# Layer 0 weights split ahead of the feed-forward tiles by TensorE and ScalarE, and decay totals kept in PSUM

**Profiler page.** The page is one execution under the profiler, slowest core; times in us unless marked ns, Lnnn a source line. Parts: engine busy times, 40 slices in busy tenths (PEclk is TensorE's granted clock), DMA queues, the critical chain, the costliest instruction groups (busy, mean ns, idle before and its releaser), DMA issues.

```text
span 1061.6 us, 23791 instructions
## 1 busy us (share of the span) xinstructions
PE 952.6 (90%) x8864; PEld 769.6 (72%) x8864; DVE 621.8 (59%) x1055; ACT 498.3 (47%) x1397; POOL 262.6 (25%) x174
## 2 busy tenths in 40 slices
PE   0254798789999999999999999999999999999998
PEld 0143576567877877787788888888888888888887
DVE  7996768588687879768863433334343343433432
ACT  1254455565656566565756545544233232332322
POOL 7662545273251533425100002340000000000000
PEclk9999999999999999999999999999999999999999
DMA  6524352434334223432410121231001010010000
GB/s 212 142 60 90 90 139 66 117 70 121 83 92 117 60 84 74 121 76 74 107 26 9 58 82 45 90 119 53 7 1 60 0 59 0 0 59 0 30 1 30
DMA packets 66631, 72.31 MB, mean 68 GB/s; under 512 B 32608, under 2 KB 47328, under 8 KB 65120
## 3 DMA queue, kind: packets, MB, share of 16 engines
q1 hardware_dynamic: 52672, 59.01, 19.9%
q10 hardware_dynamic: 13856, 11.89, 4.0%
HBM read 55.93 MB, written 14.94 MB: 67 GB/s over the span
## 4 chain that ended last, share of the span: by engine, by line
PE 74%; DVE 15%; issue 4%; DMA 4%; ACT 3%; ACTq 0%; DVEq 0%; SPq 0%
PE acc_ps L884 12%; PE h_ps L866 11%; PE h_ps L868 11%; PE h_ps L867 11%; PE acc_ps L886 11%; PE acc_ps L888 11%; DVE rk L492 7%; DVE totals L477 3%; DMA stage<-wt_dram 3%; PE a_ps L799 3%; DVE coef L439 1%; PE y_ps L839 1%; PE y_ps L844 1%; PE a_ps L809 1%; PE a_ps L823 1%
## 5 line engine op out<-in xcount | busy, mean ns | idle before, releaser
L866 PE MATMUL h_ps<-x_hi,win_hi 128*128 128x512 f32 x576 | 227.3, 395 | 24.1 <-DVE x_lo L535 10.8
L555 DVE TENSOR_TENSOR g_lo<-h_ps,g_hi 128x512 fp32r<-128x512 f32 x192 | 132.2, 689 | 174.1 <-ACT g_hi L721 174.1
L884 PE MATMUL acc_ps<-g_hi,wout_hi 128*128 128x512 f32 x576 | 233.9, 406 | 0.0
L868 PE MATMUL h_ps<-x_hi,win_lo 128*128 128x512 f32 x576 | 225.9, 392 | 0.0
L721 ACT CAST g_hi<-h_ps 128x512 fp32r<-128x512 f32 x192 | 112.7, 587 | 240.6 <-PE acc_ps L888 188.0
L867 PE MATMUL h_ps<-x_lo,win_hi 128*128 128x512 f32 x576 | 225.6, 392 | 0.0
L888 PE MATMUL acc_ps<-g_hi,wout_lo 128*128 128x512 f32 x576 | 224.9, 390 | 0.4 <-issue 0.4
L886 PE MATMUL acc_ps<-g_lo,wout_hi 128*128 128x512 f32 x576 | 225.2, 391 | 0.0
L866 PEld LDWEIGHTS h_ps<-x_hi,win_hi 128*128 128x128 f32 x576 | 108.9, 189 | 52.6 <-issue 17.9
L545 DVE SCALAR_TENSOR_TENSOR h_ps<-h_ps,g 128x512 f32<-128x512 f32 x96 | 66.8, 696 | 123.5 <-ACT g L716 123.5
L492 DVE TENSOR_TENSOR rk<-rk,totals 112x512 f32<-112x512 f32 x144 | 132.7, 921 | 0.0
(11 more groups left out here) (77 smaller groups left out, 1003.6 us busy)
## 6 DMA issues: line engine op xcount, KB each, us to landing
nat<-nat_dram SPq DMA_DIRECT2D x10, 1152.0 KB, 7.2
rk<-dt_dram SPq DMA_DIRECT2D x48, 192.0 KB, 4.1
stage<-wt_dram SPq DMA_DIRECT2D x19, 384.0 KB, 3.4
a_sb<-coef_dram SPq DMA_DIRECT2D x384, 2.0 KB
stage<-wt_dram ACTq DMA_DIRECT2D x13, 384.0 KB, 3.5
wb<-dt_dram SPq DMA_DIRECT2D x48, 96.0 KB, 3.8
v_sb<-v_dram SPq DMA_DIRECT2D x24, 192.0 KB, 4.0
x_dram<-yt ACTq DMA_DIRECT2D x96, 48.0 KB, 1.7
```

What stands on the lines that cost most here:

```text
L555: nc.vector.tensor_tensor(g_lo[:, f % 2], h_ps[f % 2][:], g_hi[:, f % 2].bitcast(F32), ALU.subtract).then_inc(S["g_lo_ready"], 1)
L866: nc.tensor.matmul(h_ps[f % 2][:], win_hi[:, p, c, cols], x_hi[:, c], start=(c == 0), stop=False)
L868: ins = nc.tensor.matmul(h_ps[f % 2][:], win_lo[:, p, c, cols], x_hi[:, c], start=False, stop=(c == KC - 1))
L884: nc.tensor.matmul(acc_ps[m][:], wout_hi[:, f // 2, f % 2, cols], g_hi[:, f % 2], start=(f == 0), stop=False)
```

**Timings so far.**

- median of 3 executions: 1064.88 us (1064.08 to 1065.25)
- the profiled execution, its time: 1063.74 us
- its span: 1061.6 us
- TensorE busy (PE): 952.6 us, 90%
- VectorE busy (DVE): 621.8 us, 59%
- ScalarE busy (ACT): 498.3 us, 47%
- GpSimd busy (POOL): 262.6 us, 25%

**Task.**

```python
for t in range(S):                       # B=4, H=8, S=768, D=48
    cur = einsum('bhd,bhe->bhde', u * k[t], v[t])
    y[t] = einsum('bhd,bhde->bhe', r[t], state + cur)
    state = w[t][..., None] * state + einsum('bhd,bhe->bhde', k[t], v[t])
x = y.transpose(0, 2, 1, 3).reshape(3072, 384)
h = x @ w_in;  g = where(h > 0, h, exp(min(h, 0)) - 1);  x = g @ w_out     # w_in 384x2048
h = x @ w_in2; out = (h * sigmoid(h)) @ w_out2
```

**Change tried.** Five raw buffers hold the pieces of layer 0: the three staging buffers and two lent by `xn`. ScalarE starts all their loads and casts the high parts. TensorE forms raw minus high in an accumulator bank (identity times raw, then minus identity times high), and ScalarE copies it out as the low part in two halves. Eight pieces are split before the attention and one with each of its eight groups; none is left for the first tile. Pieces of layer 1 go as before. The running decay totals lie in a PSUM bank of their own and are formed by a product reduction over pairs; the values' output moves to the free half of the coefficients' bank, so that a group's multiplications wait until the values before have been copied out. In the lone groups the values now come before the next group's multiplications. The second load of natural-layout inputs no longer waits for two split weights.

```diff
-            for k in range(EARLY):          # POOL; EARLY was 6, now 8
-                low_weight(k)
...
-                nc.vector.tensor_tensor(total_out, t[:, :, 0], t[:, :, 1], ALU.mult).then_inc(S["dt_chain"], 1)
+                nc.vector.tensor_reduce(total_out, t, AX.X, ALU.mult).then_inc(S["dt_chain"], 1)
...
-                return totals[0:ROWS, start:start + PAIRS * (C >> n)]
+                return totals_ps[0:ROWS, start:start + PAIRS * (C >> n)]
...
-        y_ps = bank("y_ps")
+        y_ps = a_ps[:, 0, 2 * C:4 * C]
+        totals_ps = bank("totals_ps")
...
+            def low_weight(k):                          # ScalarE
+                _, lo = weights(k)
+                for q in range(2):
+                    act.wait_ge(S["w_rest"], 2 * k + q + 1)
+                    nc.scalar.copy(lo[:, PW // 2 * q:PW // 2 * q + PW // 2],
+                                   acc_ps[(2 * k + q) % KC][:, 0:PW // 2]).then_inc(S["w_lo_ready"], 1)
+                if k + RAW < 2 * PIECES:
+                    load_weight(k + RAW)
...
             for gr in range(2 * BATCH):                 # ScalarE
-                slot((gr + 1) // 8, (gr + 1) // 2 % BATCH, 2 * ((gr + 1) % 2))
                 first_state(gr)
...
                 slot(0, gr // 2, 2 * (gr % 2) + 1)
+                slot((gr + 1) // 8, (gr + 1) // 2 % BATCH, 2 * ((gr + 1) % 2))
+                low_weight(EARLY + gr)
+                if EARLY + 1 + gr < 2 * PIECES:
+                    high_weight(0, EARLY + 1 + gr)
...
+            def split_weight(k):                        # TensorE
+                hi, _ = weights(k)
+                pe.wait_ge(S["w_hi_ready"], k + 1)
+                for q in range(2):
+                    need(pe, S["w_lo_ready"], 2 * k + q - KC + 1)
+                    cols = slice(PW // 2 * q, PW // 2 * q + PW // 2)
+                    rest = acc_ps[(2 * k + q) % KC][:, 0:PW // 2]
+                    nc.tensor.matmul(rest, ident[:], raw_weights(0, k)[:, cols], start=True, stop=False)
+                    nc.tensor.matmul(rest, minus[:], hi[:, cols], start=False, stop=True).then_inc(S["w_rest"], 1)
...
             def multiply(bt, gr, b, j):
+                need(pe, S["yt_ready"], gr)
...
             for gr in range(2 * BATCH):                 # TensorE
                 b, j = gr // 2, gr % 2
                 keys_values(b // 2, gr, b % 2, j, kv_early[j], 2)
+                values(b // 2, gr, b, j)
                 slot((gr + 1) // 8, (gr + 1) // 2 % BATCH, 2 * ((gr + 1) % 2))
-                values(b // 2, gr, b, j)
+                split_weight(EARLY + gr)
...
-FIRST_TILE = {1: [6], 2: [7], 3: [8], 4: [9], 6: [10], 7: [11], 8: [12], 9: [13], 10: [14], 11: [15]}
```

More of the change, by code:

```diff
@@ L52 @@
 STAGE = 3
+RAW = STAGE + 2
 DOUBLE = 7
-TOTALS = sum(PAIRS * (C >> n) for n in range(1, DOUBLE))
 LEVELS = ((64, 1), (32, 2), (16, 4))
@@ L101, in build @@
         e8 = sb("e8", [128, 2, 2, PAIRS, C])
-        totals = sb("totals", [128, TOTALS])
         tot_c = sb("tot_c", [128, 2, PAIRS])
@@ L109, in build @@
         ident = sb("ident", [128, 128])
+        minus = sb("minus", [128, 128], F32R)
         h_ps = [bank("h_ps0"), bank("h_ps1")]
@@ L133, in build @@
             "const_loaded", "nat_loaded", "nat1_loaded", "dt_loaded0", "dt_loaded1", "v_loaded0", "v_loaded1",
-            "diag_loaded0", "diag_loaded1", "x_early", "x_loaded", *(f"raw_loaded{x}" for x in range(STAGE)),
+            "diag_loaded0", "diag_loaded1", "x_early", "x_loaded", *(f"raw_loaded{x}" for x in range(RAW)), *(f"raw1_loaded{x}" for x in range(STAGE)),
             "c_stored", "x_stored0", "x_stored1", "z_stored",
@@ L139, in build, with raw_weights, raw_loaded, weights @@
             "levels_done", "ktok_ready", "a8_ready", "a_ready", "kv_ready", "s_updated", "y_done", "yt_ready",
-            "w_hi_ready", "w_lo_ready", "x_hi_ready", "x_lo_ready", "h_ready", "t_ready", "e_ready", "g_ready",
+            "minus_ready", "w_hi_ready", "w_rest", "w_lo_ready", "x_hi_ready", "x_lo_ready", "h_ready", "t_ready", "e_ready", "g_ready",
             "g_hi_ready", "g_lo_ready", "down_done", "sum_done", "y_act", "y_dve")}
+        spare = xn[:].rearrange("p c t -> p (c t)")
+        def raw_weights(layer, k):
+            at = k % (RAW, STAGE)[layer]
+            return stage[:, at] if at < STAGE else spare[:, PW * (at - STAGE):PW * (at - STAGE) + PW]
+        def raw_loaded(layer, k):
+            every = (RAW, STAGE)[layer]
+            return S[f"raw{'' if layer == 0 else 1}_loaded{k % every}"], 16 * (k // every + 1)
+        def weights(k):
+            kind, p = ORDER[k]
+            hi, lo = ((win_hi, win_lo), (wout_hi, wout_lo))[kind]
+            return (w[:, p].rearrange("p a b -> p (a b)") for w in (hi, lo))
         block = ctx.enter_context(nc.Block())
@@ L231, in load_x, with load_next_weights @@
                 sp.dma_start(xn[:], src).then_inc(S["x_loaded"], 16)
-            def load_weights(layer, pieces):
+            def load_next_weights(pieces):
                 for k in pieces:
-                    at = 2 * PIECES * layer + k
-                    ready(at - STAGE + 1, "w_lo_ready")
-                    sp.dma_start(stage[:, at % STAGE], wt_d[layer, k]).then_inc(S[f"raw_loaded{at % STAGE}"], 16)
+                    sp.wait_ge(S["w_lo_ready"], 4 * PIECES + max(k - STAGE + 1, 0))
+                    sp.dma_start(raw_weights(1, k), wt_d[1, k]).then_inc(raw_loaded(1, k)[0], 16)
             def ffn(layer, i):
@@ L242, in ffn @@
                 if first and layer == 1:
-                    load_weights(1, range(STAGE + len(NEXT_LAYER), 2 * PIECES))
+                    load_next_weights(range(STAGE + len(NEXT_LAYER), 2 * PIECES))
                 steps = carried(layer, i)
@@ L251, in ffn @@
                     load_x(1, n + 1, 0)
-                    load_weights(1, range(STAGE + len(NEXT_LAYER)))
+                    load_next_weights(range(STAGE + len(NEXT_LAYER)))
                 if (2, 0) in steps:
@@ L268, in _ @@
             load_dt(0, 0)
-            load_weights(0, range(STAGE))
             load_v(0, 0)
-            sp.wait_ge(S["w_lo_ready"], 2)
             sp.dma_start(nat1_rk, nat_d[1, :, 0:2]).then_inc(S["nat1_loaded"], 16)
@@ L386, in low_weight @@
             def low_weight(k):
[L388 to L392, removed]
+                hi, lo = weights(k)
+                pool.wait_ge(S["w_hi_ready"], 2 * PIECES + k + 1)
+                nc.gpsimd.tensor_tensor(lo, raw_weights(1, k), hi.bitcast(F32),
                                         ALU.subtract).then_inc(S["w_lo_ready"], 1)
@@ L421, in _ @@
             nc.vector.memset(wb[HOFF - 32:HOFF], 0.0)
-            for cleared in (*kv_early, kv_ps, y_ps[HOFF - 32:HOFF]):
+            for cleared in (*kv_early, kv_ps, y_ps[HOFF - 32:HOFF, 2 * ROWS:2 * C]):
                 nc.vector.memset(cleared, 0.0)
@@ L670, in first_state, with high_weight, load_weight @@
                                kv_early[j]).then_inc(S["s_updated"], 1)
[L672 to L676, removed]
+            def high_weight(layer, k):
+                kind, p = ORDER[k]
+                act.wait_ge(*raw_loaded(layer, k))
                 if layer == 1:
[L678 to L689, removed]
+                    act.wait_ge(S["h_ready" if kind == 0 else "down_done"], FC * (TILES - 1) + 2 * p + 2)
+                hi, _ = weights(k)
+                nc.scalar.copy(hi, raw_weights(layer, k)).then_inc(S["w_hi_ready"], 1)
+            def load_weight(k):
+                act.dma_start(raw_weights(0, k), wt_d[0, k]).then_inc(raw_loaded(0, k)[0], 16)
+            def low_weight(k):
[6 more added lines that the diff above has]
+                    load_weight(k + RAW)
             def high_x(n, c):
@@ L728, in ffn @@
                     for k in weight_steps(layer, first, last, f):
-                        high_weight(k)
+                        high_weight(1, k)
                     if f == FC - 3 and not end:
@@ L739, in ffn @@
                         high_g(*follow[1:])
-                    for k in weight_steps(layer, first, last, f):
-                        load_later(k)
                 if not end:
@@ L751, in _ @@
             act.dma_start(ident[:], id_d).then_inc(S["const_loaded"], 16)
-            for k in range(EARLY):
-                high_weight(k)
-                load_later(k)
+            for k in range(RAW):
+                load_weight(k)
+            act.wait_ge(S["const_loaded"], 32)
+            nc.scalar.activation(minus[:], ident[:], ACT.Copy, scale=-1.0).then_inc(S["minus_ready"], 1)
+            for k in range(EARLY + 1):
+                high_weight(0, k)
+                if k > 0:
+                    low_weight(k - 1)
             act.wait_ge(S["zeroed"], 2)
@@ L782, in _ @@
             pe.wait_ge(S["zeroed"], 2)
+            def split_weight(k):
+                hi, _ = weights(k)
+                pe.wait_ge(S["w_hi_ready"], k + 1)
[5 more added lines that the diff above has]
```

(21 more changed lines are left out.)

**Outcome.** New time over old: 0.9655, so faster.

The changed kernel takes 1027.84 us (median of 4, 1027.11 to 1028.65) against 1064.56 us, a ratio of 0.9655 (95% interval 0.9638 to 0.9671): 36.7 us less. Its profiled execution took 1027.35 us, with a span of 1025.2 us.

The account below looks back on a forecast made before the run. The prediction took the first tile as bound by its weights, later tiles by TensorE, and the lone attention's pace as passing from VectorE to ScalarE. 1064.9 - 24 + 1 gave about 1042 us; it predicted 1041 us, range 1027 to 1056.

Parts of the forecast that it names:

- The first tile: First tile of layer 0, bound by its weights: taking all sixteen pieces out gives some 24 us back.
- The later tiles: Tiles after the first: stay bound by TensorE, so no change in time was forecast.
- treated VectorE as hidden: Later tiles: longer reductions on VectorE are hidden, so they cost no time.
- The lone attention: Attention running alone until about 110 us: +1 us in the sum; 4 us later at worst, perhaps nothing.
- What was said of the groups: Eight lone-attention groups, 7.9 us each, paced by VectorE: VectorE's work gets shorter there and the pace passes to ScalarE.
- The price of a group: One lone-attention group on ScalarE: 6.42 us plus a high cast and two half copies, 8.4 us.
- The casts cost what was said: Added to each lone-attention group: one high cast, 0.83 us, and two half copies, each at most 0.59 us.
- The delay feared from early weight loads: Start of the attention: reading weights earlier may delay the first attention inputs by some us.

**Why the prediction was right in direction and short in size.**

The prediction was 1041 us with 1027 to 1056 us as its range; the kernel took 1027.84 us, 36.7 us less than before and only 0.84 us inside the lower end. The gain has two main causes of about equal weight: raw weights that were loaded too late for ScalarE, which waited 24.1 us for them in the first tile, and multiplications of VectorE that were held up while POOL worked: 34 of the 144 by the running totals took over 1 us before, all beside a busy POOL, and none did after. With the weight part alone (totals kept in SBUF) the kernel took 1041.7 us, 21.6 us less; with the totals in PSUM alone it took 1045.15 us, 18.1 us less. Both of these runs also have the new order of values and multiplications, which by itself changed nothing (1063.46 us against 1063.79). The two gains sum to 39.7 us, 3 us more than the whole. In the profiles the excess lies in the lone attention (3.6 and 3.9 us alone, 4.7 us together) and in tiles 1 to 3 (1.2 and 8.2 us alone, 6.6 us together).

**The first tile, forecast -24 us, measured -25.1 us.** The forecast read the loss from TensorE over 150 us, 18 of them already in the next tile: 18 us of idle time and 6 us for a mean clock of 0.95. It laid all of it on ScalarE's 24.1 us of waits for raw weights behind three staging buffers. The sum came out: TensorE's idle time fell by 18.1 us, and the busy time of the same 1363 matmuls by 6.9 us. The mean of the clock column, 0.95 before and after, hides the second part, because before it shows 1.00 for the tile's first six microseconds, in which the matmuls ran at the lower level (last section). That the clock makes up all of the 6.9 us is not shown.

The cause was the named one only for the larger part. When only the loads were issued one piece earlier, on the kernel before, ScalarE's waits for raw weights went and the first tile shrank by 15.5 us. With all splits taken out of it and the totals in SBUF, it shrank by 18.4 us. The other 6 us or so came from the totals: with them alone in PSUM and the weight waits untouched at 24.1 us, the tile shrank by 6.3 us. So it was partly luck that -24 met -25.1: the waits of 24.1 us were worth 15.5 us, and a cause that the forecast had put at nothing in this tile made up the difference.

**The later tiles, forecast unchanged ("stay bound by TensorE"), measured -6.6 us.** This step failed. TensorE was busy 272.94 of 280.64 us in tiles 1 to 3, which is not all of it. It waited 8.5 us in ten waits for the gate's low parts, which VectorE makes after the doublings that it carries; 6.0 us of that, in seven waits, lie in tiles 1 to 3. Two of TensorE's waits from 100 to 600 us before; the other, for which the profile names no releaser, belongs to the first tile and went when only the weight loads were issued earlier:

```profile
PE a_ps L823 <- issue: 10.7, 4, 5.1
PE h_ps L866 <- DVE g_lo L555: 8.5, 10, 1.8
```

One of the ten, on the timelines of POOL, VectorE and TensorE before: a multiplication of 0.68 us takes 2.33 us beside POOL, the gate's low part comes behind it, and TensorE has waited 0.97 us for that.

```profile
300.44 2.11 POOL L331 TENSOR_TENSOR prod<-prod,nat 128x768 f32<-128x768 f32 x1
300.77 2.33 DVE L492 TENSOR_TENSOR rk<-rk,totals 112x512 f32<-112x512 f32 x1
...
303.89 0.68 DVE L555 TENSOR_TENSOR g_lo<-h_ps,g_hi 128x512 fp32r<-128x512 f32 x1
...
304.62 0.50 PE L866 MATMUL h_ps<-x_hi,win_hi 128*128 128x512 f32 x1 [0.97 <-DVE g_lo L555]
```

After the change TensorE has no wait for the gate's low parts. The run with totals in PSUM alone took 8.2 us out of these tiles; the run with the weight part alone took 1.2 us out. The forecast looked only at what the reductions add to VectorE and treated VectorE as hidden; the stalls of its products were not.

**The lone attention, forecast +1 us, measured -4.7 us.** What was said of the groups held in kind. VectorE's busy time there fell from 92.0 to 67.9 us, and the pace passed to ScalarE: from the second group on they follow each other about every 6.9 us, where before they took 5.9 to 11.5 us, 7.3 us on average (the forecast had 7.9). The price of a group was too high: 8.4 us forecast, 6.89 us measured, with a weight piece in each. The casts cost what was said (0.84 us, and 0.48 us for each half copy, forecast at most 0.59), but two things beside them were missed. ScalarE waits for TensorE anyway once the values come before the next multiplications: with the totals alone in PSUM and no weights in the groups, it stood for 0.70 and 0.54 us in each group, and a group took 7.38 us. The weight copies fill these gaps. And TensorE does the group's multiplications faster beside the splits (last section).

The delay feared from early weight loads did occur, and used this gain up. VectorE starts on the first attention inputs at 15.2 us in place of 13.1 us. The first coefficients' trip through memory takes longer (9.9 us to store them against 4.5 us before), which now holds the first group's value copy on ScalarE's timeline after:

```profile
46.60 0.37 ACT L662 COPY yt<-a_ps 112x256 f32<-112x256 f32 x1 [6.50 <-PE a_ps L872]
```

So the first group begins 3.9 us earlier than before, the second 3.7 us later, and the copy that closes the eight groups starts at 98.03 us against 98.22 us. All but 0.2 us of the 4.7 us were won behind it, in a stretch that the forecast left out: the way from that copy to the first feed-forward matmul, 11.8 us before and 7.3 us after. TensorE waits there for the low part of the first tile's input, which ScalarE fetches back from memory. With the values ahead of the next multiplications, the first of these loads stands ahead of that closing copy in ScalarE's program, and no longer behind it. ScalarE and TensorE, before and then after:

```profile
98.22 0.34 ACT L627 COPY ktok<-a_ps 128x224 f32<-128x224 f32 x1 [2.84 <-PE a_ps L809]
100.42 0.42 ACTq L701 DMA_DIRECT2D xn<-x_dram  x1
109.98 0.77 PE L866 MATMUL h_ps<-x_hi,win_hi 128*128 128x512 f32 x1 [10.77 <-DVE x_lo L535]
```

```profile
94.87 0.41 ACTq L717 DMA_DIRECT2D xn<-x_dram  x1
98.03 0.35 ACT L639 COPY ktok<-a_ps 128x224 f32<-128x224 f32 x1 [1.81 <-PE a_ps L843]
105.30 0.77 PE L903 MATMUL h_ps<-x_hi,win_hi 128*128 128x512 f32 x1 [4.16 <-DVE x_lo L547]
```

The new order is enough for this: this way took 6.5 us with the value outputs and their order alone, 7.0 us with the weight part alone and 6.6 us with the totals alone, but 11.5 us with only the loads one piece earlier, where the order is the old one. By itself the order won almost nothing, because its closing copy came only at 102.3 us.

**What the move off POOL was worth.** Loads one piece earlier and totals in PSUM together, on the kernel before, took 1031.63 us. Only some 4 to 5 us are left for taking the split to TensorE and ScalarE and ahead of the first tile; in the profiles 3.4 us of it lie in the first tile. Which part of these is the place and which the engine was not run.

**What to carry to other kernels.**

Where a load is issued only one step before its use, look at the distance before you move the work: one index and the wait that belongs to it gave 15 us here. An engine that is busy 80% of a stretch (VectorE in tiles 1 to 3, 223 of 281 us) can still be what the bottleneck waits for, so look for its row among the bottleneck's waits before calling it hidden. When VectorE's times for one shape spread from 0.67 to 2.4 us beside a busy POOL, try to have one operand in PSUM. When the order of an engine's program changes, look for the transfers that it starts: here a load that moved ahead of a wait was worth some 4 us at the end of the lone attention.

**What the runs showed of the hardware.**

**One operand in PSUM took the spread away.** The groups by line of VectorE in the first 100 us after the change hold both kinds of the same 112x512 multiply, one with its factor in SBUF (`wb`) and one with it in PSUM:

```profile
L504 DVE TENSOR_TENSOR rk<-rk,totals_ps 112x512 f32<-112x512 f32 x30 | 20.3, 676 | 0.0
L502 DVE COPY e_rk<-rk 112x512 f32<-112x512 f32 x15 | 8.7, 578 | 0.0
...
L504 DVE TENSOR_TENSOR rk<-rk,wb 112x512 f32<-112x512 f32 x5 | 7.0, 1395 | 0.0
```

The mean is 0.676 us against 1.395 us. In the Trainium skill, "SBUF — State Buffer", section "Who interferes with whom", a VectorE instruction with two SBUF inputs contends with a GpSimd instruction that reads SBUF, and one with at most one such input does not, outside the two-port modes. These rows agree, and so does the timeline: of all 24 multiplications by `wb` after the change, the four that overlap POOL's work took 1.1 to 2.0 us, and the other 20 at most 0.69 us. Copies from SBUF to SBUF stretched too, from a mean of 0.421 us before to 0.578 us after in that stretch. After the change every one of them (`e_rk`) that took over 0.51 us ran while POOL was busy; that POOL is the cause there as well was not tried.

**TensorE's clock was at the lower level behind waits, and the lone groups ran faster beside the splits.** On TensorE's timeline before, the first feed-forward matmuls, which follow a wait of 10.8 us, start 0.43 us apart, the later ones 0.23 us; 512 columns in 0.43 us is the 1.2 GHz level. The clock column shows 1.00 for 110 to 114 us all the same, so it can't be trusted ahead of the first change that the profile records.

```profile
110.54 0.63 PE L867 MATMUL h_ps<-x_lo,win_hi 128*128 128x512 f32 x1
110.97 0.63 PE L868 MATMUL h_ps<-x_hi,win_lo 128*128 128x512 f32 x1
...
116.60 0.39 PE L868 MATMUL h_ps<-x_hi,win_lo 128*128 128x512 f32 x1
116.83 0.40 PE L866 MATMUL h_ps<-x_hi,win_hi 128*128 128x512 f32 x1
```

Later in that tile the column fell where TensorE stood: 0.83 in ten microseconds with 5.69 us of work, where the kernel after has 1.00 in twenty without a gap. Before and then after (columns as in the earlier trace rows):

```profile
160.00:170.00 10.00, 5.69 (x36) 4.35 (x37) 9.87 (x12) 5.01 (x22) 6.65 (x6) 0.83 0.22 53
```

```profile
160.00:180.00 20.00, 20.00 (x233) 15.91 (x233) 14.34 (x31) 11.31 (x35) 6.67 (x4) 1.00 0.37 110
```

The same step of a lone group, before and then after:

```profile
66.67 1.34 PE L799 MATMUL a_ps<-e_rk 48*64 48x64 f32 x52
```

```profile
62.23 0.97 PE L833 MATMUL a_ps<-e_rk 48*64 48x64 f32 x53
```

After, the splits' 384-wide matmuls keep TensorE busier between the groups (22.62 us of 62 to 92 us, clock 0.88, against 15.62 us before), and this step takes 0.97 us. With the totals alone in PSUM, in the new order but without the splits, it took 1.34 us as before. In the Trainium skill, "TensorE: Matmul & The Clock Gate", section "What's actually happening", the low level is the default and activity releases it, which fits both traces. No run here changed the clock alone, so its share of a group's 6.89 us is argued, not shown.
